# Attention, two mixtures of experts on one core: last tile's scores on TensorE, early bids, and one search round ahead of a phase in place of four

## Chip, core and metric

The kernel runs on 1 core of one Trainium2 chip. Its time is the device time of a run in microseconds (us). Engines: PE is TensorE (PEld its weight loads), DVE VectorE, ACT ScalarE, POOL GpSimd, SP SyncE (it only issues DMAs here).

## What is computed

Three stages follow each other, each on the whole output of the one before (N = 4608 tokens of width D = 512, E = 8 experts, hidden width F = 1024):

```python
kv = einsum('bhsd,bhse->bhde', k, v); out = einsum('bhsd,bhde->bhse', q, kv)   # attention
x  = out / sqrt(mean(out**2) + 1e-6) * g_norm

e_idx = argmax(x @ w_gate)                       # first mixture: one expert per token
for e in range(E):
    m = e_idx == e
    x1[m] = factor[m] * (relu(x[m] @ w1[e]) @ w2[e])

logits = x1 @ w_gate2                            # second mixture: every expert takes cap = N // E = 576 tokens
order = argsort(-logits.flatten())
for idx in order:                                # best (token, expert) pair first
    tok, e = idx // E, idx % E
    if assigned[tok] >= 0 or counts[e] >= cap: continue
    assigned[tok] = e; counts[e] += 1
for e in range(E):
    out[assigned == e] = relu(x1[assigned == e] @ w21[e]) @ w22[e]
```

## The kernel before

**First mixture.** 43 tiles of 128 rows, sorted by expert. A tile takes 24 matmuls of its first layer, 24 of its second, and 12 transposes; every product is made of three (high x high, high x low, low x high, `w_hi`/`w_lo`, `xT_hi`/`xT_lo`, `hT_hi`/`hT_lo`). ACT makes the high parts, DVE the low ones (`rows_low`, `hT_low`, `weights_low`), ACT also scales the tile's rows into `ys` (L906) and stores them to `y_rows` by a DMA. DVE makes the second mixture's logits of a tile in `scores(t)`: eight instructions, one per expert, that multiply the 512 columns by a row of the gate and sum them (L1202). The scores of the last two tiles are made after PE has ended the mixture.

**The choice of the tokens.** The greedy order is computed expert by expert, by `select(kk, u)` on DVE with `search(kk, n)` on PE: 8 selections of 19 steps each. A selection starts with the bids (each token's best score and expert, 43 tiles at once, L1285 to L1292). Then 8 rounds look for a threshold, 4 bits each. Round r is step 2r (DVE compares all scores with 15 thresholds, L1299; PE counts with 44 small matmuls, L773 and L775) and step 2r+1 (DVE `ind`, L1301; one matmul, L778). Step 16 sums up (L781); from it follows the expert (`expert_i`, L1336), and SP loads this expert's weights. Step 17 (`mtot_h`, L784) gives positions, step 18 (`ra`, L787, 43 matmuls) the list: `gat_i`, and last `sca_i` (L1376), on which POOL gathers the rows of the expert's tiles from `y_rows` (L578). The selection ends with an update of `score`, and the next one's bids follow.

**Second mixture.** Eight phases, one per chosen expert, of 5 tiles each (w = 5 kk + tile). PE's program for a tile: first layer in two halves (12 matmuls each), the transposes of the next tile's gathered rows (L723), second layer of the tile before (24 matmuls), transposes of h (L730). After every 6 matmuls lies a point, so a tile has 8 and a phase 40. At 19 of these points (`POINTS`) PE takes a step of a selection that runs ahead, and it waits there until DVE has asked for it. `EARLY` says how many steps of the selection after next lie in a phase: with 8, step 8 of the next phase's selection stands at point 0, its list (18) at point 23, and steps 0 to 7 of the one after at points 28 to 38. The gaps between steps are one list: 1 and 2 points in turn, then 4 (16 to 17) and 7 (17 to 18).

In order on DVE, `ask` puts out a step, then `beside_step` runs the low parts that are due there (`DUTIES`: h for `hT_low`, x for `rows_low`; `LOW_BESIDE`: a piece of `w_lo`), and only then does DVE wait for PE's answer. Selections 2 to 7 stand in a loop on DVE that is passed three times, two selections each; so selections 4 and 6 begin after a return to the loop's head.

Weights: 4 MB per expert, 8 pieces (4 of each layer). SP loads them with two in flight (`load_phase`: piece i waits until piece i-2 has landed), ACT casts `w_hi` once all 8 have landed (`weights_high`, L939), DVE subtracts `w_lo` (L1237). For the next phase ACT casts pieces 0, 1 after tile 3; 2, 3 in tile 4; 4, 5 at its end; 6, 7 in tile 0.

Ahead of the first phase PE runs the 19 steps of selection 0 and then steps 0 to 7 of selection 1, and only then the transposes of the first gathered rows (L723).

## Time and profile before

| | |
|---|---|
| median of 3 runs | 1497.14 us (1497.01 to 1498.32) |
| the profiled execution | 1500.03 us, of which the span from first to last instruction is 1498.2 us |
| mean granted TensorE clock | 0.938 |
| PE matmul / weight load | 1315.6 us (88%) / 1084.6 us (72%) |
| DVE / ACT / POOL | 974.1 us (65%) / 441.3 us (29%) / 397.5 us (27%) |
| PE in 40 slices of 37.5 us | 5988718898999999999993169999999999999997 |
| PE clock | 9989858999999999999996569999999999999999 |

Busy tenths are read by place: the 22nd and 23rd slice (786 to 861 us) are where the choice of selection 0 runs and PE shows 3 and 1; from the 25th on the second mixture shows 9 throughout. A busy PE says little in the second mixture; what counts are the idle times just before its search steps, which a row shows in square brackets with what ended them.

### The profile page before, as it was taken

How to read it: one execution, taken by the hardware profiler on the slowest of the kernel's cores; microseconds unless marked ns; L12 is line 12 of the kernel's file. 1: busy time of each engine (PE TensorE's matmuls, PEld its weight loads, DVE VectorE, ACT ScalarE, POOL GpSimd, SP SyncE). 2: the span in 40 equal slices, each digit the busy share in tenths (PEclk: the TensorE clock that was granted, in tenths of full speed). 3: DMA queues.
4: the chain of work that ended last, by engine and by line, in shares of the span. 5: the costliest groups of instructions: out<-in, count | busy, mean ns of one | idle time of the engine just before them, and what ended most of it. 6: DMA issues, size and time to landing. Idle time of an engine off the chain costs nothing.

```text
span 1498.2 us, 26945 instructions
## 1 busy us (share of the span) xinstructions
PE 1315.6 (88%) x9724; PEld 1084.6 (72%) x9724; DVE 974.1 (65%) x2214; ACT 441.3 (29%) x784; POOL 397.5 (27%) x324
## 2 busy tenths in 40 slices
PE   5988718898999999999993169999999999999997
PEld 5877616786888888888882157878777777787885
DVE  1566793677567677776667768585758585767420
ACT  1655522122222222222220032423232323233431
POOL 1244426747616172480000001111111111111110
PEclk9989858999999999999996569999999999999999
DMA  9999128694514143241100304040404132222310
GB/s 218 253 271 289 57 45 297 220 352 154 156 43 155 42 157 106 89 146 49 43 22 15 124 18 148 30 152 30 145 30 132 50 117 65 82 93 84 104 32 18
DMA packets 71168, 173.48 MB, mean 116 GB/s; under 512 B 11624, under 2 KB 30136, under 8 KB 70400
## 3 DMA queue, kind: packets, MB, share of 16 engines
q1 hardware_dynamic: 46576, 108.61, 24.8%
q0 software_dynamic: 12368, 40.92, 8.6%
q10 hardware_dynamic: 12096, 22.19, 4.7%
q8 instruction: 87, 1.43, 0.4%
q14 instruction: 41, 0.34, 0.1%
HBM read 130.47 MB, written 41.23 MB: 115 GB/s over the span
## 4 chain that ended last, share of the span: by engine, by line
PE 67%; DVE 16%; DMA 6%; issue 5%; POOL 5%; ACT 1%; SPq 0%; DVEq 0%; POOLq 0%; ACTq 0%
PE bank L687 50%; PE bank L775 5%; PE bank L730 4%; POOL w_lo L524 3%; PE o_ps L648 2%; DMA xst<-x_rows,tok_i 2%; DMA x_sorted<-xst 1%; DMA v_sb<-in_v 1%; PE kv_ps L614 1%; POOL w_hi L522 1%; DMA w_sb<-in_moe_w 1%; PE bank L723 1%; PE bank L716 1%; DVE xrow L1052 1%; PE qt_ps L636 1%
## 5 line engine op out<-in xcount | busy, mean ns | idle before, releaser
L1202 DVE SCALAR_TENSOR_TENSOR bank<-bank,factor,wg2b 128x512 f32<-128x512 f32 x344 | 260.6, 758 | 10.8
L1189 DVE TENSOR_TENSOR hT_lo<-bank,hT_hi 128x512 fp32r<-128x512 f32 x166 | 107.0, 685 | 194.0 <-ACT hT_hi L932 185.0
L899 ACT ACTIVATE h<-bank 128x512 f32<-128x512 f32 x166 | 99.2, 598 | 356.8 <-PE bank L687 335.7
L687 PE MATMUL bank<-w_hi,xT_hi 128*128 (+1 forms) x664 | 193.1, 413 | 10.7 <-POOL w_lo L524 6.4
L687 PE MATMUL bank<-w_lo,xT_hi 128*128 (+1 forms) x664 | 190.6, 403 | 0.4 <-DVE w_lo L1237 0.4
L687 PE MATMUL bank<-w_hi,hT_hi 128*128 (+1 forms) x664 | 180.8, 411 | 6.2 <-DVE score L1205 3.3
L687 PE MATMUL bank<-w_hi,xT_lo 128*128 (+1 forms) x664 | 182.9, 397 | 0.0
L578 POOL DMA_INDIRECT xg<-y_rows,gat_i x40 | 41.6, 1040 | 502.3 <-DVE sca_i L1376 283.1
L687 PE MATMUL bank<-w_lo,hT_hi 128*128 (+1 forms) x664 | 173.4, 402 | 0.0
L687 PE MATMUL bank<-w_hi,hT_lo 128*128 (+1 forms) x664 | 171.0, 398 | 0.0
L687 PEld LDWEIGHTS bank<-w_hi,xT_lo 128*128 128x128 f32 x664 | 125.6, 189 | 30.5 <-issue 0.2
L687 PEld LDWEIGHTS bank<-w_lo,hT_hi 128*128 128x128 f32 x664 | 125.9, 191 | 29.4
L687 PEld LDWEIGHTS bank<-w_hi,hT_lo 128*128 128x128 f32 x664 | 124.2, 189 | 29.1
L687 PEld LDWEIGHTS bank<-w_hi,xT_hi 128*128 128x128 f32 x664 | 120.1, 193 | 33.8 <-issue 12.4
L687 PEld LDWEIGHTS bank<-w_lo,xT_hi 128*128 128x128 f32 x664 | 123.9, 191 | 28.0 <-DVE w_lo L1237 0.9
L687 PEld LDWEIGHTS bank<-w_hi,hT_hi 128*128 128x128 f32 x664 | 119.1, 191 | 28.2 <-issue 6.2
L524 POOL TENSOR_TENSOR w_lo<-w_sb,w_hi 128x1024 fp32r<-128x1024 f32 x56 | 134.3, 2398 | 4.5
L522 POOL CAST w_hi<-w_sb 128x1024 fp32r<-128x1024 f32 x56 | 58.3, 1041 | 183.0 <-DMA w_sb<-in_moe_w 183.0
L585 POOL DMA_INDIRECT out<-y,sca_i x40 | 44.8, 1120 | 230.2 <-ACT y L927 228.1
L1183 DVE TENSOR_TENSOR xT_lo<-bank,xT_hi 128x512 fp32r<-128x512 f32 x83 | 57.2, 690 | 72.6 <-ACT xT_hi L917 71.3
L932 ACT ACTIVATE hT_hi<-bank 128x512 fp32r<-128x512 f32 x166 | 90.8, 598 | 45.6 <-PE bank L730 33.7
L906 ACT ACTIVATE y<-bank,factor 128x512 f32<-128x512 f32 x43 | 29.5, 687 | 218.4 <-PE bank L687 193.5
(238 smaller groups left out, 1803.1 us busy)
## 6 DMA issues: line engine op xcount, KB each, us to landing
w_sb<-in_moe_w SPq DMA_DIRECT2D x112, 512.0 KB, 5.0
y_rows<-y ACTq DMA_DIRECT2D x43, 256.0 KB
x_sorted<-xst SPq DMA_DIRECT2D x41, 260.0 KB
xg<-x_sorted ACTq DMA_DIRECT2D x41, 260.0 KB
k_sb<-in_k SPq DMA_DIRECT2D x16, 576.0 KB, 15.5
...
```

The source lines that it names most:

```text
L522: pool.tensor_copy(w_hi[:, 1 - e % 2, cols(i)], w_sb[:, e % 2, cols(i)]).then_inc(s_phi, 1)
L524: pool.tensor_tensor(w_lo[:, e % 2, cols(i)], w_sb[:, e % 2, cols(i)], w_hi[:, 1 - e % 2, cols(i)].bitcast(F32), ALU.subtract).then_inc(s_ ...
L578: pool.indirect_dma_start(out=xgs[w % 2][:, 0:DM], out_offset=None, in_=y_rows[:, :], in_offset=bass.IndirectOffsetOnAxis(ap=gat_i[:, w:w ...
L585: pool.indirect_dma_start(out=out[:, :], out_offset=bass.IndirectOffsetOnAxis(ap=sca_i[0:rows, w:w + 1], axis=0), in_=ys[w % 2][0:rows, :] ...
L687: mm = pe.matmul(ps, a[:, i % chunks, :], b[:, i % chunks, cols], start=(i == 0), stop=(i == 3 * chunks - 1))
L730: mm = pe.transpose(th_ps[half][:, i * P:(i + 1) * P], h[:, half * 4 + i:F:FC], ident[:, :])
L775: mm = pe.matmul(cps[:, 0:NTH], bid[:, g, :], cmp[:, g, :], start=False, stop=(g == T1 - 1))
L899: act.activation(h[:, half * HALF:(half + 1) * HALF], h_ps[half][:, :], ACT.Relu).then_inc(s_h, 1)
L932: act.activation(hT_hi[:, half * 4:(half + 1) * 4, :].rearrange("p a b -> p (a b)"), th_ps[half][:, :], ACT.Copy).then_inc(s_hT, 1)
L1183: dve.tensor_tensor(xT_lo[:, :, :].rearrange("p a b -> p (a b)"), tx_ps[:, :], xT_hi[:, :, :].rearrange("p a b -> p (a b)").bitcast(F32), ...
L1189: dve.tensor_tensor(hT_lo[:, half * 4:(half + 1) * 4, :].rearrange("p a b -> p (a b)"), th_ps[half][:, :], hT_hi[:, half * 4:(half + 1) * ...
L1202: ch.link(dve.scalar_tensor_tensor(out=prod_ps[:, :], in0=y1_ps[t % 2][:, :], scalar=factor[:, t:t + 1], in1=wg2b[:, e, :], op0=ALU.mult, ...
```

## The change

- `EARLY` is 2 in place of 8. The points move by six steps: in a phase, step 2 of the next phase's selection is at point 0, step 16 at 21, 17 at 25, the list at 32, and steps 0 and 1 of the selection after next at 37 and 38.
- Ahead of the first phase PE runs no step of selection 1. All of its 19 steps stand inside phase 0, at points of their own (`FIRST`, with their own duties).
- `w_lo` of pieces 0 and 1 of the next phase are made right behind its list (`behind_list`), the others beside steps 0, 1, 3, 4, 5, 6. For the first phase: pieces 0 to 3 and the first rows' low part behind the list, pieces 4 to 7 beside steps 0 to 3.
- SP no longer waits between pieces: all 8 of an expert are in flight together.
- The last tile's scores: PE turns its rows (4 transposes), ACT copies them, PE multiplies them by `wg2_sb` (4 matmuls), DVE caps the result.
- Bids and first comparison of tiles 0 to 39 are made on DVE inside the first mixture (at its tile 41); of tiles 40 to 42 after it. Some small set-up moves to tile 39. For this `a3`, `cmp` and others get room of their own; `taken` is copied, not cleared and added to, in selection 0.

```diff
-    EARLY = 8
+    EARLY = 2
...
+    FIRST = [3, 4, 6, 7, 9, 10, 11, 12, 14, 15, 16, 17, 19, 20, 22, 23, 25, 29, 34]
...
-    LOW_BESIDE = [EARLY - 4, EARLY - 3, EARLY - 2, EARLY - 1, EARLY + 4, EARLY + 5, EARLY + 6, EARLY + 7]
+    LOW_BEHIND_LIST = (0, 1)
+    LOW_BESIDE = {0: 2, 1: 3, 3: 4, 4: 5, 5: 6, 6: 7}
+    FIRST_LOW_BEHIND_LIST = (0, 1, 2, 3)
+    FIRST_LOW_BESIDE = {0: 4, 1: 5, 2: 6, 3: 7}
...
                 for i in range(PIECES):
-                    wait_pos(sp, s_wp[i % 2], (kk * (PIECES // 2) + i // 2) * 16)
-                    alone(sp)
                     sp.dma_start(w_sb[:, u, i * w_piece:(i + 1) * w_piece], ...
...
+            pe.wait_ge(s_y, T1)
+            for c in range(KC):
+                mm = pe.transpose(tx_ps[:, c * P:(c + 1) * P], ys[(T1 - 1) % 2][:, c * P:(c + 1) * P], ident[:, :])
+            mm.then_inc(s_yt, 1)
+            pe.wait_ge(s_ytc, 1)
+            for c in range(KC):
+                mm = pe.matmul(th_ps[0][:, 0:E], h[:, c * P:(c + 1) * P], wg2_sb[:, c, :], start=(c == 0), stop=(c == KC - 1))
+            mm.then_inc(s_ysc, 1)
...
             for n in range(STEPS):
                 search(0, n)
-            for n in range(EARLY):
-                search(1, n)
             y_rows_in(0, 0, 0)
...
-            for t in range(T1 + 2):
+            for t in range(T1 + 1):
                 if t > 2:
                     scores(t - 2)
...
+                if t == T1 - 2:
+                    dve.wait_ge(s_sc, T1 - 3)
+                    dve.wait_ge(s_clear, 1)
+                    bid_on(known)
+                    ch.inc(compare(known, thr0[:, 0, :]))
+            dve.wait_ge(s_ysc, 1)
+            dve.wait_ge(s_sc, T1 - 1)
+            link(dve.tensor_scalar(score[:, T1 - 1, :], th_ps[0][:, 0:E], cap_v[:, T1 - 1:T1], None, ALU.min))
...
                 dve.scalar_tensor_tensor(out=sca_i[:, bass.ds(kk * T2, T2)], ...).then_inc(s_list, 1)
+                behind_list(kk, u)
```

Where this moves instructions, in three places. The first is PE's program between the list of selection 0 (`ra,ohb`) and the first layer of the second mixture (`xT_hi`). Before:

```order
3581 L787 MATMUL bank<-ra,ohb 128x20 x43
3582 L773 MATMUL bank<-ones_h,room_n 128x15
3583 L775 MATMUL bank<-cmp,bid 128x15 x43
3584 L778 MATMUL bank<-ind,ones_h 128x15
...
3592 L775 MATMUL bank<-cmp,bid 128x15 x43
3593 L778 MATMUL bank<-ind,ones_h 128x15
3594 L723 MATMUL bank<-ident,xg 128x128 x4
3595 L687 MATMUL bank<-w_hi,xT_hi 128x512 x4
```

The same place now:

```order
3583 L813 MATMUL bank<-ra,ohb 128x20 x43
3584 L739 MATMUL bank<-ident,xg 128x128 x4
3585 L703 MATMUL bank<-w_hi,xT_hi 128x512 x4
3586 L703 MATMUL bank<-w_lo,xT_hi 128x512 x4
3587 L703 MATMUL bank<-w_hi,xT_lo 128x512 x4
3588 L703 MATMUL bank<-w_hi,xT_hi 128x512 x4
3589 L703 MATMUL bank<-w_lo,xT_hi 128x512 x4
3590 L703 MATMUL bank<-w_hi,xT_lo 128x512 x4
3591 L799 MATMUL bank<-ones_h,room_n 128x15
3592 L801 MATMUL bank<-cmp,bid 128x15 x43
3593 L739 MATMUL bank<-ident,xg 128x128 x4
3594 L804 MATMUL bank<-ind,ones_h 128x15
```

Eight steps of selection 1 no longer stand between the list and the phase; the first of them comes 24 matmuls into it.

The second place is PE's program in phase 1, from the list of the next phase (`ra,ohb`) to step 0 of the selection after next (`ones_h,room_n`). Before:

```order
3738 L787 MATMUL bank<-ra,ohb 128x20 x43
3739 L730 MATMUL bank<-ident,h 128x128 x8
3740 L687 MATMUL bank<-w_hi,xT_hi 128x512 x4
3741 L687 MATMUL bank<-w_lo,xT_hi 128x512 x4
3742 L687 MATMUL bank<-w_hi,xT_lo 128x512 x4
3743 L687 MATMUL bank<-w_hi,xT_hi 128x512 x4
3744 L687 MATMUL bank<-w_lo,xT_hi 128x512 x4
3745 L687 MATMUL bank<-w_hi,xT_lo 128x512 x4
3746 L723 MATMUL bank<-ident,xg 128x128 x4
3747 L687 MATMUL bank<-w_hi,hT_hi 128x512 x6
3748 L773 MATMUL bank<-ones_h,room_n 128x15
```

Now:

```order
3757 L813 MATMUL bank<-ra,ohb 128x20 x43
3758 L703 MATMUL bank<-w_lo,xT_hi 128x512 x2
3759 L703 MATMUL bank<-w_hi,xT_lo 128x512 x4
3760 L703 MATMUL bank<-w_hi,xT_hi 128x512 x4
3761 L703 MATMUL bank<-w_lo,xT_hi 128x512 x4
3762 L703 MATMUL bank<-w_hi,xT_lo 128x512 x4
3763 L739 MATMUL bank<-ident,xg 128x128 x4
3764 L703 MATMUL bank<-w_hi,hT_hi 128x512 x8
3765 L703 MATMUL bank<-w_lo,hT_hi 128x512 x4
3766 L799 MATMUL bank<-ones_h,room_n 128x15
```

Both have 30 matmuls and 4 transposes of rows between the two steps; the 8 transposes of h are no longer among them, and the transposes of rows, which now are those of the next phase's first tile, come 18 matmuls after the list.

The third is DVE's program in the same stretch, from the list to the next selection's first operation. Before:

```order
687 L1376 SCALAR_TENSOR_TENSOR sca_i<-lst 128x5
688 L1379 TENSOR_REDUCE m<-a 128x43
689 L1380 TENSOR_SCALAR m<-m 128x43
690 L1381 TENSOR_SCALAR e<-e 128x8
691 L1382 TENSOR_TENSOR score<-score,m 128x344
692 L1383 TENSOR_TENSOR score<-score,e 128x344
```

Now:

```order
693 L1440 SCALAR_TENSOR_TENSOR sca_i<-lst 128x5
694 L1293 TENSOR_TENSOR w_lo<-w_sb,w_hi 128x1024 x2
695 L1444 TENSOR_REDUCE m<-a 128x43
696 L1445 TENSOR_SCALAR m<-m 128x43
697 L1446 TENSOR_SCALAR e<-e 128x8
698 L1447 TENSOR_TENSOR score<-score,m 128x344
699 L1448 TENSOR_TENSOR score<-score,e 128x344
```

Two pieces of `w_lo` stand between the list and the update of the scores.

## Rows read from the trace of the kernel before

**Rows 1.** Timeline, end of first mixture: start us, us, engine, line, operation [idle before <-releaser]
```profile
786.94 1.29 DVE L1189 TENSOR_TENSOR hT_lo<-bank,hT_hi 128x512 fp32r<-128x512 f32 x2 [3.83 <-ACT hT_hi L932]
793.44 0.69 ACT L906 ACTIVATE y<-bank,factor 128x512 f32<-128x512 f32 x1 [6.05 <-PE bank L687]
794.95 0.23 DVE L1205 TENSOR_SCALAR score<-sc_raw,cap_v 128x8 f32<-128x8 f32 x1
...
803.64 0.49 DVE L1286 TENSOR_REDUCE best<-score 128x43 f32<-128x344 f32 x1
...
807.58 0.20 PE L773 MATMUL bank<-ones_h,room_n 128*128 128x15 f16 x1 [14.18 <-DVE cmp L1299]
```

**Rows 2.** Timeline, selection 0 to the second mixture's first matmuls
```profile
839.58 0.14 DVE L1336 TENSOR_SCALAR expert_i<-sc 1x1 int32<-1x1 f32 x1
856.06 0.17 DVE L1376 SCALAR_TENSOR_TENSOR sca_i<-lst 128x5 int32<-128x5 f32 x1
857.02 1.33 POOL L578 DMA_INDIRECT xg<-y_rows,gat_i  x1 [185.17 <-DVE sca_i L1376]
861.19 5.79 ACT L939 ACTIVATE w_hi<-w_sb 128x1024 fp32r<-128x1024 f32 x6 [67.06 <-SPq L473]
875.41 1.10 PE L723 MATMUL bank<-ident,xg 128*128 128x128 f32 x4
877.28 2.05 PE L687 MATMUL bank<-w_hi,xT_hi 128*128 128x512 f32 x4 [0.78 <-ACT xT_hi L917]
```

**Rows 3.** The gathers of rows, POOL's instruction to landing
```profile
DMA to landing us min/median/max: 3.3/3.4/5.1
```

**Rows 4.** DMA part of the page: weight pieces, KB each, us to landing
```profile
w_sb<-in_moe_w SPq DMA_DIRECT2D x112, 512.0 KB, 5.0
```

**Rows 5.** Engines by stretch; last three: TensorE clock, DMA share, GB/s (4 MB queued at once)
```profile
130.00:135.00 5.00, 5.00 (x54) 4.28 (x53) 2.74 (x5) 2.54 (x7) 0.00 (x0) 0.86 1.08 412
```

**Rows 6.** Timeline, waits and steps inside phase 0
```profile
891.57 0.20 PE L773 MATMUL bank<-ones_h,room_n 128*128 128x15 f16 x1 [3.57 <-DVE cmp L1299]
...
912.58 0.18 PE L784 MATMUL bank<-mtot_h,before_h 128*128 128x1 f16 x1 [0.88 <-DVE mtot_h L1356]
...
922.97 1.25 PE L787 MATMUL bank<-ra,ohb 128*128 128x20 f16 x43
```

**Rows 7.** Timeline, phase 2: list to step 0, with DVE's return to its loop between
```profile
1076.64 1.25 PE L787 MATMUL bank<-ra,ohb 128*128 128x20 f16 x43
...
1078.53 0.17 DVE L1376 SCALAR_TENSOR_TENSOR sca_i<-lst 128x5 f32 x1
...
1084.48 0.16 DVE L1285 TENSOR_SCALAR room_n<-room 1x8 f16<-1x8 f32 x1 [3.96 <-issue]
...
1088.51 0.18 PE L773 MATMUL bank<-ones_h,room_n 128*128 128x15 f16 x1 [2.15 <-DVE cmp L1299]
```

**Rows 8.** Timeline, PE in phase 3: list, transposes of rows, step 0, without a return
```profile
1157.41 1.24 PE L787 MATMUL bank<-ra,ohb 128*128 128x20 f16 x43
...
1165.08 0.63 PE L723 MATMUL bank<-ident,xg 128*128 128x128 f32 x4
1165.47 1.65 PE L687 MATMUL bank<-w_hi,hT_hi 128*128 128x512 f32 x6
1166.96 0.18 PE L773 MATMUL bank<-ones_h,room_n 128*128 128x15 f16 x1
```

**Rows 9.** Timeline, all engines, phase 1: points 4 to 6 of tile 0
```profile
965.63 0.69 DVE L1183 TENSOR_TENSOR xT_lo<-bank,xT_hi 128x512 fp32r<-128x512 f32 x1 [1.72 <-ACT xT_hi L917]
...
966.97 0.83 DVE L1299 TENSOR_TENSOR cmp<-best,thr_i 128x645 f16<-128x645 f32 x1
...
968.45 0.18 PE L773 MATMUL bank<-ones_h,room_n 128*128 128x15 f16 x1
```

**Rows 10.** Timeline, DVE in phase 7: four pieces of w_lo in a row
```profile
1416.01 4.62 DVE L1237 TENSOR_TENSOR w_lo<-w_sb,w_hi 128x1024 fp32r<-128x1024 f32 x4
```

**Rows 11.** Engines by stretch, after the wait of 2.15 us in rows 7; clock third from the end
```profile
1090.20:1093.90 3.70, 3.70 (x11) 2.59 (x10) 1.94 (x9) 0.00 (x0) 0.00 (x0) 0.55 0.00 0
```

More of the change, by code:

```diff
@@ L104, in build @@
     assert all(n != EARLY or ("x", T2 - 1) not in d for n, d in DUTIES.items())
-    LOW_BESIDE = [EARLY - 4, EARLY - 3, EARLY - 2, EARLY - 1, EARLY + 4, EARLY + 5, EARLY + 6, EARLY + 7]
-    PIECES = len(LOW_BESIDE)
+    FIRST = [3, 4, 6, 7, 9, 10, 11, 12, 14, 15, 16, 17, 19, 20, 22, 23, 25, 29, 34]
+    assert len(FIRST) == STEPS and FIRST[-1] < POINTS[-EARLY]
+    FIRST_DUTIES = {n: [] for n in range(STEPS)}
+    for g in range(T2):
+        for kind, due, need in (("h", 8 * g, 8 * g + 5), ("x", 8 * g + 4, 8 * g + 8)):
+            if (kind, g) != ("h", 0) and all((kind, g) not in DUTIES[n] for n in range(EARLY)):
+                p = min(x for x in FIRST if x >= due)
+                assert p <= need
+                FIRST_DUTIES[FIRST.index(p)].append((kind, g))
+    PIECES = 8
+    LOW_BEHIND_LIST = (0, 1)
+    LOW_BESIDE = {0: 2, 1: 3, 3: 4, 4: 5, 5: 6, 6: 7}
+    FIRST_LOW_BEHIND_LIST = (0, 1, 2, 3)
+    FIRST_LOW_BESIDE = {0: 4, 1: 5, 2: 6, 3: 7}
     with ExitStack() as ctx:
@@ L792, in searches @@
             def searches(kk, i):
+                first = isinstance(kk, int) and kk == 0
+                if first and i in FIRST:
+                    search(1, FIRST.index(i))
                 if i in POINTS:
@@ L797, in searches @@
                     ahead = kk + 1 if n < STEPS else kk + 2
-                    if not (isinstance(kk, int) and ahead >= E):
+                    if not (first and ahead == 1) and not (isinstance(kk, int) and ahead >= E):
                         search(ahead, n % STEPS)
@@ L1205, in scores, with bid_on, compare, less_room @@
                 dve.tensor_scalar(score[:, t, :], sc_raw[:, :], cap_v[:, t:t + 1], None, ALU.min).then_inc(s_sc, 1)
+            def bid_on(gs):
+                n = gs.stop - gs.start
+                full = [P, n, E]
+                link(dve.tensor_reduce(best[:, gs], score[:, gs, :], AX, ALU.max))
+                ch.inc(dve.tensor_scalar(m43[:, 1, gs], best[:, gs], -INPLAY, 100.0, ALU.is_lt, ALU.mult))
+                link(dve.tensor_tensor(a3[:, gs, :], score[:, gs, :], best[:, gs].unsqueeze(2).to_broadcast(full), ALU.is_equal))
+                link(dve.tensor_tensor(a3[:, gs, :], a3[:, gs, :], rank8[:, :].unsqueeze(1).to_broadcast(full), ALU.mult))
+                link(dve.tensor_reduce(m43[:, 0, gs], a3[:, gs, :], AX, ALU.max))
+                link(dve.tensor_tensor(m43[:, 0, gs], m43[:, 0, gs], m43[:, 1, gs], ALU.add))
+                link(dve.tensor_tensor(bid[:, gs, 0:E], a3[:, gs, :], m43[:, 0, gs].unsqueeze(2).to_broadcast(full), ALU.is_equal))
+            def compare(gs, thr):
+                full = [P, gs.stop - gs.start, NTH]
+                return dve.tensor_tensor(cmp[:, gs, :], best[:, gs].unsqueeze(2).to_broadcast(full),
+                                         thr.bitcast(F32).unsqueeze(1).to_broadcast(full), ALU.is_ge)
+            def less_room():
+                ch.inc(dve.tensor_scalar(room_n[0:1, 0:E], room[0:1, :], -1.0, None, ALU.mult))
+            known = slice(0, T1 - 3)
+            rest = slice(T1 - 3, T1)
             factor_kept(0)
@@ L1238, in weights_low, with duties @@
                                   ALU.subtract).then_inc(s_wlo, 1)
-            def duties(kk, u, n):
+            def duties(kk, u, n, table):
                 fixed = isinstance(kk, int)
-                for kind, g in DUTIES[n]:
+                for kind, g in table[n]:
                     tile = kk * T2 + g
@@ L1250, in beside_step, with behind_list @@
             def beside_step(kk, u, n):
-                if isinstance(kk, int) and kk == 0:
+                fixed = isinstance(kk, int)
+                if fixed and kk == 0:
                     return
-                if n == EARLY and isinstance(kk, int) and kk == 1:
-                    rows_low(T1)
-                if n >= EARLY:
-                    duties(kk - 1, 1 - u, n)
-                elif not (isinstance(kk, int) and kk == 1):
-                    duties(kk - 2, u, n)
-                if n in LOW_BESIDE:
-                    weights_low(kk - 1, 1 - u, LOW_BESIDE.index(n))
+                if fixed and kk == 1:
+                    duties(0, 0, n, FIRST_DUTIES)
+                    if n in FIRST_LOW_BESIDE:
+                        weights_low(0, 0, FIRST_LOW_BESIDE[n])
+                    return
+                if n >= EARLY:
+                    duties(kk - 1, 1 - u, n, DUTIES)
+                else:
+                    duties(kk - 2, u, n, DUTIES)
+                if n in LOW_BESIDE:
+                    weights_low(kk - 1, 1 - u, LOW_BESIDE[n])
+            def behind_list(kk, u):
+                first = isinstance(kk, int) and kk == 0
+                for i in FIRST_LOW_BEHIND_LIST if first else LOW_BEHIND_LIST:
+                    weights_low(kk, u, i)
+                if first:
+                    rows_low(T1)
             def select(kk, u):
```

103 lines of the change are left out of this document (54 added, 49 removed).

## The prediction

> **What bounds the kernel now.** I read the page's slices first: PE is full in the second mixture and nearly empty from 794 to 875 us. Then the timeline of that gap, engine by engine, and then the timeline of one phase, looking only at PE's search steps and at what stands in brackets before them.
>
> In the gap everything hangs on DVE. ACT has the last tile's rows at 794.1 (793.44 + 0.69), DVE begins the last tile's scores only after 794.95 + 0.23, makes the bids from 803.64, and PE's first search step comes at 807.58, after 14.18 us of waiting [rows 1]. Selection 0 then names its expert at 839.58 and has its list at 856.06. The weights are down and ACT casts them from 861.19, the rows are gathered by POOL at 857.02, yet PE turns them only at 875.41, because the steps of selection 1 stand in between, and the first matmul is at 877.28 [rows 2]. So both transfers are early, and the steps are the bound: if these go, gather and weights are next.
>
> In a phase PE is the bound and DVE's chain shows only in places: 0.88 us at step 17, 2.15 us at step 0 where DVE has gone back to the head of its loop (3.96 us idle, ended by issue), and none at step 0 of phase 3, where there was no return [rows 6 to 8]. These steps are where the moved order decides.
>
> **The gap: what goes.** (a) The first search step. From ys at 794.1 the new path is 4 transposes (at most the 1.10 of the 4 slow ones in rows 2), a copy of 512 columns on ACT (at most the 0.69 of rows 1), and 4 matmuls of 8 columns, not in the trace: above zero, at most another 1.10. With a hand-over of about 0.1 each that is 795.9 to 797.4; I take 796.7, nearer the upper end because PE's clock is falling there. DVE has by then ended tile 41's scores (795.2). Then eight operations on three tiles and a comparison, about 0.2 each like the smallest in rows 1 and 2 (0.14 to 0.23): 1.8 us. First step at 798.6, 9.0 earlier (8.2 to 9.8). The bids of 40 tiles cost no more than the 3.9 us from 803.64 to 807.5, and DVE idles 3.83 us before the low part of the last tile's h [rows 1]; they lie in that idle time. Were it used up, PE's second layer of tile 42 would start late by the rest, some tenths.
>
> (b) Selection 0 itself keeps its steps; the copy of `taken` saves 0.1 to 0.4. List at 847.0 (856.06 - 9.1), gather at 847.9.
>
> (c) What is late next. Rows: 3.3 to 5.1 us to landing, mostly 3.4 [rows 3]; POOL's first instruction is longer by 0.4 than the later ones, so 3.7: 851.6. From PE's transposes to its first matmul it takes 1.87 (875.41 to 877.28), so the first matmul is at 853.5, 23.8 us earlier (22.4 to 24.2). Weights: the expert is known at 830.6, and all must be down 5.8 us (ACT's casts) before the transposes end at 852.7, so the load may take 16.3 us. Now it takes 21.6 (839.58 to 861.19), with two pieces in flight of 5.0 us each [rows 4]. With 4 MB queued at once the trace shows 412 GB/s at a full DMA share [rows 5]: 4.19 MB in 10.2, and what a piece needs above its own 1.3 us, 3.7, once: 13.9 us. This fits. If the load gained nothing, the start would come 5.3 later.
>
> **Phase 0: what it costs.** 19 + 2 steps in place of 11 + 8: one more of the long kind, 1.2 us [rows 6]. Waits, against the present ones:
> - Points 4 and 6 of tile 0, with no second layer between. DVE waits there for ACT's xT_hi as now (3.57 us) [rows 6], then makes one piece of w_lo more, 1.15 (a quarter of 4.62) [rows 10], and a threshold with two more small operations: +1.5.
> - Step 17: 0.88 now. Beside step 16 stands a pair of hT_lo (1.29) in place of one xT_lo (0.69), and 4 transposes in place of 8 lie on PE's side: +1.0.
> - The list: PE now takes 10.4 us from step 17 to it without a wait (912.58 to 922.97), five points in place of seven take 2.8 off (6 matmuls are 1.4 to 1.5, rows 8). DVE's chain is at most 10.4, less 0.6 for a shorter duty. So the wait is 0 to 1.7; I take 1.0.
> - After the list at point 34 come only 18 matmuls and 4 transposes until step 0 of selection 2: 5.8 us with the list. DVE needs 10.2 (next part): +4.4, most of it already at the transposes, which wait for the gather.
> - TensorE's clock after such waits: behind the 2.15 us wait it is granted 0.55 (so mostly its lower level, 1.2 GHz) for 3.7 us, which costs 1.6 [rows 11]. I take 0.9 here, since part of the slow stretch lies in the next wait.
>
> Together +10.0 (6 to 13).
>
> **Phases 1 to 6: what it costs.** From the list's start to step 0 PE takes 9.55 (1157.41 to 1166.96); 8 transposes of h are no longer in it, twice the 0.4 of four (1165.08 to 1165.47): 8.75 [rows 8]. DVE takes 1088.51 - 1076.64 - 3.96 = 7.9 without a return [rows 7], and with two pieces of w_lo 10.2. The margin of 1.6 turns into a wait of 1.5. That holds in phases 1, 3 and 5 (+4.4). In phases 2 and 4 DVE returns to its loop's head; there is no margin to use, and the wait grows by 2.3 + 0.8 = 3.1 each (+6.2). The gather: `sca_i` 1.9 after the list, POOL 0.4 to 1.0 later, landing 3.4: 5.7 to 6.3, against PE at 8.75 - 2.9 - 0.4 = 5.5. It lies inside the wait for step 0, except in phase 6, which has no selection after next: +0.4.
>
> Point 4 of tile 0: DVE ends its comparison at 967.80, PE comes at 968.45 [rows 9]. Piece 6 of w_lo now stands before that comparison, 1.15 for a margin of 0.65: +0.5, in six phases +3.0. The other steps keep the duties they had or have two points to hide one piece. The weights: from step 16 (point 21) to where DVE first needs a cast piece I count 11 points, the transposes between and the wait at step 17, some 21 us, less 2.1 to the expert and 1.0 for the cast: the load has 17.9, and takes 13.9. Waits at steps 16 and 17 stay, since their distances do.
>
> Together +14.0 (9 to 19).
>
> **Sum.** -23.8 + 10.0 + 14.0 = +0.2 on the profiled execution's 1500.0, whose span is 1498.2. That execution lies 2.9 above the median of the runs; on the median's scale 1497.1 + 0.2 = 1497.3.
>
> **Rivals.**
> 1. PE comes to its steps later than the count of matmuls says (a step costs more around it than its own matmuls), so DVE's chain is better covered. With 0.8 more of cover at each place: the six waits at point 6 vanish (-3.0), the three at step 0 and phase 0's list and step 17 lose 0.8 each (-4.0): 1490.3. For it: the second layer's 6 matmuls next to a step take 1.49 and not 1.4 (rows 8). Against it: that is 0.1, and the wait after a return is measured, not counted.
> 2. Slower: the clock. Two waits now lie close together behind each list (gather, step 0), beside a list that is 43 tiny matmuls. If this makes the clock fall as in rows 11, each of phases 1 to 5 loses 1.6 (in 2 and 4 it falls now too, the longer wait costs perhaps 0.8 more there), and phase 0 another 1.6: 3 x 1.6 + 2 x 0.8 + 1.6 = +8.0: 1505.3. It decides where the 0.3 and 1.2 us together count like one of 2.15. Against it: PE's waits of 0.88 leave no trace in the clock.
>
> The Trainium skill (TensorE: Matmul & The Clock Gate, "HAM oscillation: how this bites in real kernels") says that waits for data which return in every stretch of work let the clock drop each time, and that the stretch after each then runs at half rate. By that rule it would be this rival's time; rows 11 show it for one wait, no row here for two short ones.
> 3. Slower: the load gains nothing from being queued at once, 21.6 us. Then +5.3 at the start, some 4 in phase 0, and 3.7 past its 17.9 in phases 1 to 5: +28, so 1525. Against it stands rows 5.
> 4. The change does its part in the gap only, because the gather or casts gate the start later than I think: each microsecond there is one in the time; this is within the ranges.
>
> **Chances.** The forecast case 0.52, with 1493 to 1502 of its own; rival 1 0.22; rival 2 0.20; rival 3 0.06. A measurement tells 0.2% (3.0 us) from no change, so faster is below 1494.1 and slower above 1500.1. The first case gives faster 0.10, same 0.31, slower 0.11; rival 1 faster 0.20, same 0.02; rival 2 slower 0.18, same 0.02; rival 3 slower. Faster 0.30, same 0.35, slower 0.35. From rival 1 with its own error to rival 2 with its own: 1488 to 1508; rival 3 and the far ends are left out.
>
> **What would show it.** First search step near 798.6; PE's first matmul of the second mixture near 853.5, and ACT's casts ending before it; phase 1 starting some 14 us earlier than now; a period of phases 1, 3 and 5 longer by 2.0, of 2 and 4 by 3.6. Waits on PE: for `cmp` at step 0 1.5 and 5.4, for the gathered rows 0.3 or none, for `cmp` at point 6 0.5. I am wrong if the first matmul is later than 856, if waits on `w_lo` or on ACT's casts show in phases 1 to 6, if step 0 finds DVE ready, or if the clock is under 1.0 in phases 1, 3 or 5.

## Result, and the profile after

| | before | changed |
|---|---|---|
| median of 6 runs of each | 1497.73 us (1496.92 to 1504.13) | 1511.11 us (1507.85 to 1513.87) |
| ratio of the means | | 1.0077 (95%: 1.0052 to 1.0103) |
| a second set (30 and 8 runs) | 1500.04 us | 1510.44 us, ratio 1.0072 (1.0049 to 1.0095) |
| profiled execution: time, span | 1500.03, 1498.2 us | 1510.30, 1508.5 us |

The change makes the kernel 0.7% to 0.8% slower, some 11 us by the ratios. 1497.3 us had been forecast, and the range ended at 1508.

I read the new trace against the moment at which ScalarE has the last tile's rows, since the two executions reach it at different times: 793.44 us before [rows 1], 796.96 now. The engines at the end of the first mixture (start, duration, operation, in brackets the idle time before it and what ended it):

```profile
796.96 0.69 ACT L933 ACTIVATE y<-bank,factor 128x512 f32<-128x512 f32 x1 [6.05 <-PE bank L703]
797.70 0.66 PE L783 MATMUL bank<-ident,y 128*128 128x128 f32 x4 [0.78 <-ACT y L933]
798.39 0.60 ACT L1003 ACTIVATE h<-bank 128x512 f32<-128x512 f32 x1 [0.75 <-PE bank L783]
799.04 1.06 PE L787 MATMUL bank<-wg_sb,h 128*128 128x8 f32 x8 [0.69 <-ACT h L1003]
800.14 0.22 DVE L1287 TENSOR_SCALAR score<-bank,cap_v 128x8 f32<-128x8 f32 x1 [1.44 <-PE bank L787]
802.00 0.19 PE L799 MATMUL bank<-ones_h,room_n 128*128 128x15 f16 x1 [1.90 <-DVE cmp L1249]
```

The first search step is 5.04 us behind the rows, where it was 14.14: 9.1 earlier, as forecast (9.0). Then the start of the second mixture:

```profile
833.98 0.14 DVE L1397 TENSOR_SCALAR expert_i<-sc 1x1 int32<-1x1 f32 x1
848.05 5.79 ACT L966 ACTIVATE w_hi<-w_sb 128x1024 fp32r<-128x1024 f32 x6 [49.05 <-SPq L489]
851.24 1.20 POOL L594 DMA_INDIRECT xg<-y_rows,gat_i  x1 [176.00 <-DVE sca_i L1440]
854.81 1.13 PE L739 MATMUL bank<-ident,xg 128*128 128x128 f32 x4 [4.99 <-DMA xg<-y_rows,gat_i]
```

ScalarE's casts begin 14.07 us behind the expert's name (forecast 13.9), where it was 21.6 [rows 2]; they end at 853.84. TensorE waits for the gather alone, and its first matmul is at 856.72, or 59.76 behind the rows of the last tile, where it was 83.84: 24.1 us gained, 23.8 forecast. (The forecast's sign of being wrong, a first matmul later than 856, is met only because this profile's first mixture ends 3.5 us later.) All this is lost again, and more, inside the phases. Their lengths, from the row transposes of tile 1 of one phase to those of the next, in us (so column 0 runs from inside phase 0 to inside phase 1; the list of the next phase's rows and the steps of the selections behind it lie in it):

| phase | 0 | 1 | 2 | 3 | 4 | 5 | 6 |
|---|---|---|---|---|---|---|---|
| before | 76.3 | 76.9 | 80.6 | 77.8 | 80.1 | 76.9 | 69.6 |
| changed | 89.1 | 79.0 | 84.0 | 80.0 | 83.8 | 79.0 | 75.0 |
| changed, second profile | 89.1 | 79.0 | 84.0 | 80.0 | 83.9 | 79.0 | 75.0 |

TensorE's longest waits in phase 0: at point 6 of tile 0, at step 17, at the list (step 18), and for the gathered rows behind the list:

```profile
871.81 0.20 PE L799 MATMUL bank<-ones_h,room_n 128*128 128x15 f16 x1 [5.14 <-DVE cmp L1249]
921.81 0.18 PE L810 MATMUL bank<-mtot_h,before_h 128*128 128x1 f16 x1 [1.88 <-DVE mtot_h L1420]
930.86 1.24 PE L813 MATMUL bank<-ra,ohb 128*128 128x20 f16 x43 [0.86 <-DVE ra L1433]
937.08 1.13 PE L739 MATMUL bank<-ident,xg 128*128 128x128 f32 x4 [3.49 <-DMA xg<-y_rows,gat_i]
```

Behind the list in the steady phases, the first pair in phase 1, then in phase 2, where VectorE returns to its loop's head:

```profile
1017.17 0.74 PE L739 MATMUL bank<-ident,xg 128*128 128x128 f32 x4 [1.04 <-DMA xg<-y_rows,gat_i]
1020.92 0.18 PE L799 MATMUL bank<-ones_h,room_n 128*128 128x15 f16 x1 [0.21 <-DVE cmp L1249]
1103.43 0.18 PE L799 MATMUL bank<-ones_h,room_n 128*128 128x15 f16 x1 [3.54 <-DVE cmp L1249]
```

The gather is awaited in every phase up to 6. The granted clock (the column behind POOL's) is 1.00 throughout phases 1, 3, 5 and 6, its upper level; in phases 2 and 4 it falls behind the waits of 3.54 and 3.41 us, as it did there before behind 2.15 [rows 11] and 1.57:

```profile
1014.00:1024.00 10.00, 8.75 (x79) 6.63 (x78) 9.62 (x21) 2.98 (x4) 4.62 (x5) 1.00 0.42 133
1103.43:1107.20 3.77, 3.77 (x50) 2.94 (x50) 2.89 (x4) 0.00 (x0) 0.00 (x0) 0.62 0.00 0
```

Around phase 0 it is low three times: until 862.02, since the choice of selection 0 left TensorE nearly idle, and again around the 5.14 us and behind the 3.49 us:

```profile
856.72:861.97 5.25, 5.25 (x12) 4.09 (x13) 4.94 (x14) 0.00 (x0) 0.44 (x1) 0.50 0.20 53
871.81:879.77 7.96, 7.69 (x65) 6.41 (x66) 4.96 (x10) 1.19 (x2) 0.00 (x0) 0.54 0.01 2
937.08:941.96 4.88, 4.88 (x16) 3.85 (x17) 4.67 (x11) 0.60 (x1) 2.18 (x3) 0.65 0.57 181
```

### The profile page after: what moved, and what is told of

Its sections match the earlier page's. It is cut to its first block, busy times and chain, and to the rows that moved or that the text cites. A ratio compares the mean times of both kernels' runs of the same rounds, so it can differ in the third digit from the quotient of the medians.

```text
span 1508.5 us, 26877 instructions
## 1 busy us (share of the span) xinstructions
PE 1326.3 (88%) x9736; PEld 1089.2 (72%) x9736; DVE 969.9 (64%) x2205; ACT 442.5 (29%) x785; POOL 399.4 (26%) x324
## 3 DMA queue, kind: packets, MB, share of 16 engines
q1 hardware_dynamic: 46576, 108.61, 23.8%
## 4 chain that ended last, share of the span: by engine, by line
PE 63%; DVE 17%; DMA 6%; issue 6%; POOL 5%; ACT 2%; SPq 0%; DVEq 0%; POOLq 0%; ACTq 0%
PE bank L703 47%; PE bank L801 4%; PE bank L746 4%; POOL w_lo L540 3%; PE o_ps L664 2%; DMA xst<-x_rows,tok_i 2%; PE kv_ps L630 1%; DMA v_sb<-in_v 1%; POOL xst L566 1%; DVE cmp L1249 1%; POOL w_hi L538 1%; DMA x_sorted<-xst 1%; DVE xrow L1081 1%; PE bank L732 1%; DMA w_sb<-in_moe_w 1%
## 5 line engine op out<-in xcount | busy, mean ns | idle before, releaser
L1231 DVE SCALAR_TENSOR_TENSOR bank<-bank,factor,wg2b 128x512 f32<-128x512 f32 x336 | 254.5, 758 | 10.4
L594 POOL DMA_INDIRECT xg<-y_rows,gat_i x40 | 45.3, 1133 | 539.2 <-DVE sca_i L1440 408.1
L703 PEld LDWEIGHTS bank<-w_hi,xT_hi 128*128 128x128 f32 x664 | 119.3, 192 | 31.2 <-issue 10.2
```

The source lines that it names most:

```text
L594: pool.indirect_dma_start(out=xgs[w % 2][:, 0:DM], out_offset=None, in_=y_rows[:, :], in_offset=bass.IndirectOffsetOnAxis(ap=gat_i[:, w:w ...
L703: mm = pe.matmul(ps, a[:, i % chunks, :], b[:, i % chunks, cols], start=(i == 0), stop=(i == 3 * chunks - 1))
L1231: ch.link(dve.scalar_tensor_tensor(out=prod_ps[:, :], in0=y1_ps[t % 2][:, :], scalar=factor[:, t:t + 1], in1=wg2b[:, e, :], op0=ALU.mult, ...
```

## The experiments

Each was timed in one set of rounds with the kernel before, and its ratio is to that. Profiles differ by up to 9 us in when the first mixture ends, so lengths of phases are read as in the table above; there they repeat within 0.4 us as long as the clock falls at the same places. One fall is worth about 1.6 us, as experiment 3 shows.

**1. The last tile's part alone** (`last_tile`): the kernel before, with the scores on TensorE, the early bids and the memory order they need.

```diff
+            act.activation(h[:, 0:DM], tx_ps[:, :], ACT.Copy).then_inc(s_ytc, 1)
...
+                    bid_on(known)
```

> The kernel before, with only one part of the change: the last tile's scores on TensorE, and bids and first comparison of 40 tiles inside the first mixture (with the memory order that this needs). EARLY stays 8, SP's waits stay. Theory: the change is a good part and a bad part. Read against the end of the first mixture, the gap gave back 24.1 us (as forecast) and phases 1 to 5 cost 13.5 (forecast 13.2), but phase 0 cost 12.1 (forecast 10.0) and phase 6 cost 5.3 (forecast 0.9), because the six steps of selection 7 that left phase 5 stand in phase 6. The part tried here is 9.1 of the 24.1: first search step 9 us after the rows of the last tile instead of 18, the first matmul of the second mixture near 868.3 instead of 877.3, all waits in the phases as before: 1488.6 us. Rival: the new memory order or the set-up inside the mixture is what made the changed kernel reach its first mixture 5.8 us and leave it 3.5 us later: then the same offset shows here before 240 us, and the time is 1492 to 1494. Second rival: the bids inside the mixture hold up the second layer of tile 42 by a microsecond or more.

1490.45 us, ratio 0.9928 (0.9904 to 0.9951). The first step is as near the rows as in the changed kernel:

```profile
795.13 0.66 PE L771 MATMUL bank<-ident,y 128*128 128x128 f32 x4 [0.78 <-ACT y L920]
799.44 0.19 PE L787 MATMUL bank<-ones_h,room_n 128*128 128x15 f16 x1 [1.91 <-DVE cmp L1236]
```

All phases have the lengths of before (76.1, 76.9, 81.0, 77.6, 80.2, 76.8, 69.6), and the last phase begins 9.4 us nearer to the last tile's rows, so this part is worth its 9 us in full. Its list of the first mixture's tiles came at 204.0 us, 4 later than before, and still the kernel is faster by 10.8. Neither rival (the memory order, bids that hold up tile 42) shows.

**2. The moved steps alone** (`steps`): the changed kernel with that part taken back.

```diff
-            for t in range(T1 + 1):
+            for t in range(T1 + 2):
...
-                if first:
-                    bid_on(rest)
-                else:
-                    less_room()
-                    bid_on(every)
+                less_room()
+                bid_on(every)
```

> The changed kernel without that part: last tile's scores on VectorE, all bids after the mixture, memory order as before. EARLY is 2, selection 1 lies in phase 0, SP does not wait between pieces. Theory: against the kernel before the gap gains 15, phase 0 loses 12, phases 1 to 5 13.5, phase 6 5.3: +16, so 1513.5 us; phase 6 has 17 steps on PE where before has 11. By the rival of the memory order the first mixture begins at the time of the kernel before (229.3 us for the first turned rows), by chance it may lie anywhere from 229 to 235. If the parts of the change did not add up, the time would be under 1510.

1518.24 us, ratio 1.0124 (1.0095 to 1.0153), some 5 us above what was expected. Tile 1 of phase 0 comes 15.1 us earlier than before, phases 0 to 6 are longer by 10.7, 2.4, 4.3, 2.3, 4.2, 2.3 and 5.1: 16.4 us lost in all. The two parts add up (16.4 lost, 9.4 gained, against 6.8 lost by the whole change); moving the steps is what costs.

**3. Pieces in flight together** (`queue_only`, `queue_back`): SP's waits taken from the kernel before, and put back into the changed one.

```diff
                 for i in range(PIECES):
-                    wait_pos(sp, s_wp[i % 2], (kk * (PIECES // 2) + i // 2) * 16)
-                    alone(sp)
```

> The kernel before, with only SP's waits between the pieces taken away: all 8 pieces of an expert's weights in flight together. Theory: the load takes 14 us in place of 21.6 but nothing waits for it, so 1497.7, within 2 us. Rival: the burst of 4 MB at once collides with gathers, stores and scatters; then gathered rows land later than 3.4 us or y stores hold up ACT, and the time is over 1500.

1501.5 us, ratio 1.0013 (0.9994 to 1.0033), 0.9 above the 1500.6 of the kernel before in the same set: nothing, as expected. Its trace shows one thing by the way. In phase 2 TensorE waits 2.15 us at step 0, as it did before, but here the clock stays up:

```profile
1092.70 0.18 PE L771 MATMUL bank<-ones_h,room_n 128*128 128x15 f16 x1 [2.15 <-DVE cmp L1297]
1094.38 1.09 PE L685 MATMUL bank<-w_lo,hT_hi 128*128 128x512 f32 x4
```

The kernel before has 1.58 for such matmuls:

```profile
1088.51 0.18 PE L773 MATMUL bank<-ones_h,room_n 128*128 128x15 f16 x1 [2.15 <-DVE cmp L1299]
1090.18 1.58 PE L687 MATMUL bank<-w_lo,hT_hi 128*128 128x512 f32 x4
```

Phase 2 takes 79.1 in place of 80.6 and phase 4 78.7 in place of 80.1, with the same waits to 0.3 us. So the same wait can let the clock fall or not, and the fall itself costs about 1.6 us.

> The changed kernel with SP's waits between pieces put back. The forecast held that the load then takes 21.6 us, ends 5.3 us too late for the start, some 4 too late in phase 0, and 3.7 past its 17.9 in phases 1 to 5, 28 us in all (1539). Theory now: the start's 2 to 6 us are real since casts and gather end close together there (casts from 848.05, gather awaited until 854.8), the later ones show as waits for w_hi or w_lo of 1 to 4 us each: 1520 to 1539. Rival: DVE's own work hides the later load, and only the start shows: 1513 to 1517. It also gives a second look at where the first mixture starts with the new memory order.

1541.02 us, ratio 1.0265 (1.0236 to 1.0295). The load takes 22.0 us (832.90 to 854.93; 21.6 in the kernel before), and the first matmul waits for ScalarE:

```profile
832.90 0.14 DVE L1399 TENSOR_SCALAR expert_i<-sc 1x1 int32<-1x1 f32 x1
854.93 5.79 ACT L968 ACTIVATE w_hi<-w_sb 128x1024 fp32r<-128x1024 f32 x6 [57.03 <-SPq L491]
861.34 2.04 PE L705 MATMUL bank<-w_hi,xT_hi 128*128 128x512 f32 x4 [4.62 <-ACT xT_hi L946]
```

Phase 0 is 5.4 longer than in the changed kernel, phases 1 to 5 by 3.9 to 5.2 each. TensorE's waits at the comparisons (`cmp`) grow from 16.2 to 39.7 us in all, the longest to 8.3, and the clock, which did not fall in phases 1, 3 and 5, is low for 3.4 to 6.8 us in each. So with the old load the new order costs some 30 us more.

**4. The changed kernel again** (`after_again`).

> The changed kernel once more, unaltered. In the four kernels of the first set the list of the first mixture's tiles came at 201.7 to 204.0 us (before 199.7, changed 205.5), with the old memory order as with the new, while every stretch behind the end of the first mixture repeated within 0.3 us. Theory: the difference of the two profiles ahead of the first mixture is chance; read from the last second layer of the first mixture the end lies 6.8 us later than before (634.1 to 640.8 us behind it for the row transposes of tile 1 of phase 7), and the ratio comes to between 1.004 and 1.008. Rival: the first set-up and attention of the changed kernel are slower in truth: the tile list again at 205 us or later, ratio 1.008 to 1.01.

Ratio 1.0072. The list of the first mixture's tiles came at 202.1 us (205.5 in the first profile) and the lengths of all phases repeated (table above). Over the profiles it came at 199.7 to 203.1 us with the old memory order (4 profiles) and at 202.1 to 205.6 with the new (10). The same kernel differs by 3.4, so most of this is chance; whether the new order adds a microsecond or two is not settled.

**5. Three more long steps in phase 6** (`phase6_more`), in the kernel before.

```diff
+                    for _ in range(2 if more else 1):    # selection 7, steps 8, 10, 12
                         pe.matmul(cps[:, 0:NTH], room_n[:, :], ones_h[:, 0:NTH], ...
```

> The kernel before, with the 44 matmuls of selection 7's steps 8, 10 and 12 made twice in phase 6 (the same sums again; the short steps between are not doubled). It is the price of three more long steps on TensorE in the one phase that has 11 steps in place of 19. Theory: phase 6 is bound by TensorE there and each long step costs its own 1.1 to 1.25 us, so phase 6 is 3.3 to 3.8 us longer and the whole +3.5 us; this is most of the 5.3 which phase 6 costs in the changed kernel with its six more steps, where the forecast had 0.9. Rival: TensorE waits for VectorE in phase 6, the steps lie in that wait and cost nothing; then the 5.3 come from waits, and this run shows under 1 us.

1508.41 us, ratio 1.0053 (1.0032 to 1.0074). Tile 1 of phase 6 comes 2.2 us later after that of phase 5 (the first two of them), and phase 7's another 1.1 later: 3.4 us, 1.1 for each. The steps are not hidden. (The ratio says 5 to 11 us; the 3.4 is what the traces show.)

**6. EARLY = 4** (`early4`, `early4q`): on the kernel of experiment 1, with one number changed, and again without SP's waits.

```diff
-    EARLY = 8
+    EARLY = 4
```

> The last tile's part of the change on the kernel before, and EARLY = 4 in place of 8, with nothing else: four steps (two rounds) of selection 1 stay ahead of phase 0, w_lo's pieces stay at the same points, since the order only turns by two whole rounds of 3 points. Against the kernel with the last tile's part alone (1490.4): gap -9.2 (four steps of VectorE at 2.3 each), phase 6 +3.4 (it gets 15 steps in place of 11, by the 5.3 that six cost in the changed kernel). If the steady phases keep their 1.6 of waits, 1484.6 us. Step 16 stands 6 points later, at 18, so with two pieces in flight the load (21.6 us) ends only some 3 us before ScalarE's casts of pieces 0 and 1: rival 1 says this is late in some phases, waits on ScalarE's casts of 1 to 3 us in each, 1490 to 1500; at the start the load would be about 1 us late too. Rival 2: fewer steps ahead of a phase cost in every phase as in the changed kernel (2.0 to 3.4), then 1498.

> As the run before it, and all 8 pieces of an expert's weights in flight together. Theory: the load has 7 us more to spare; if the two-in-flight load is late in EARLY = 4, this one is faster by that, and stands at 1484 to 1486; if it was not late, both are the same. The rival that fewer steps ahead of a phase cost in every phase gives 1497 here as well.

1495.77 us and 1496.58 us, ratios 0.9973 (0.9952 to 0.9994) and 0.9974 (0.9955 to 0.9993): 5 us slower than experiment 1, not 6 faster, and the load has no part in it. The traces show 2.4 us of these 5. Against `last_tile` the gap is 6.9 us shorter (expected 9.2, as four times the mean of 2.3 a step; but that mean holds the wait of 6.5 us before step 0, which stays). Phase 6 is 3.5 longer (expected 3.4), and phases 0 to 5 cost 0.6 to 1.9 each, 5.8 in all. TensorE's waits at steps 17 and 16 over the second mixture (engine, line, releaser: us in total, times, longest), in `last_tile`:

```profile
PE bank L798 <- DVE mtot_h L1396: 7.2, 7, 1.1
PE bank L795 <- DVE sums_h L1361: 3.6, 7, 0.5
```

and in `early4`:

```profile
PE bank L798 <- DVE mtot_h L1396: 8.9, 7, 1.4
PE bank L795 <- DVE sums_h L1361: 6.6, 7, 0.9
```

Steps 16 and 17 now meet other matmuls and transposes between their points, and each is late by 0.1 to 0.4 more. In phases 0 to 5 all waits of TensorE together are 5.7 us longer, which is the whole of the 5.8: 3.8 at steps 16 and 17, 0.7 at step 0 behind the returns to the loop's head, and 1.2 in pauses in phase 3 that no other engine ended. My expectation that a turned order leaves the waits alone was wrong.

**7. Another table for phase 0** (`first_later`), in the changed kernel.

```diff
-    FIRST = [3, 4, 6, 7, 9, 10, 11, 12, 14, 15, ...
+    FIRST = [3, 4, 8, 9, 10, 11, 12, 13, 14, 15, ...
```

> The changed kernel with another table for phase 0 alone: steps 2 to 7 of selection 1 at points 8 to 13 in place of 6, 7, 9, 10, 11, 12, so that TensorE does not stand at point 6 of tile 0 (where nothing but other points follows) but goes on with the transposes of h and the first layer of tile 1. Theory: phase 0 cost 12.1 in place of the forecast 10.0 because TensorE's clock was low for 2.7 us of time and not 0.9, half of it behind the wait of 5.14 us at point 6. This run takes the wait away and the slow stretch behind it: 5.1 less a few tenths and 1.4, phase 0 shorter by 5 to 6.5, the time 1504 to 1505. Rival: VectorE's chain bounds phase 0 as a whole; then the wait only moves to later steps and phase 0 keeps its length within 1.5 us, 1509 to 1511.

1506.08 us, ratio 1.0032 (1.0014 to 1.0049). Phase 0 takes 85.4 in place of 89.1. The wait of 5.14 becomes one of 2.12 (at point 8) and one of 0.36, 2.7 of the 3.7 gained; the clock is low for 6.8 us there in place of 13.7, and I put the rest to that. Less than I expected, and more than the rival allowed.

**8. The two pieces of w_lo moved from the list to steps 0 and 1** (`low_moved`), in the changed kernel.

```diff
-    LOW_BEHIND_LIST = (0, 1)
-    LOW_BESIDE = {0: 2, 1: 3, 3: 4, 4: 5, 5: 6, 6: 7}
+    LOW_BEHIND_LIST = ()
+    LOW_BESIDE = {0: (0, 1), 1: (2, 3), 3: (4,), 4: (5,), 5: (6,), 6: (7,)}
```

> The changed kernel with the two pieces of w_lo that stand right behind each list from selection 1 on put beside steps 0 and 1 instead (two pieces beside each). VectorE does the same work, but the bids and step 0 come 2.3 us earlier. Theory, as in the forecast: these pieces are what TensorE waits for at step 0: 3.4 to 3.5 us in phases 2 and 4 fall to about 1.2, 0.2 to 0.3 in phases 1, 3 and 5 to none, and the wait for the gathered rows (0.9 to 1.0) stays, since no piece stands in its way. The wait moves to step 1 where two pieces lie now beside step 0: 1 to 2.3 us in each phase. In all within 3 us of the changed kernel, 1507 to 1513. Rival: it is the gather and the clock behind it that cost the phases, then waits at step 0 hardly change.

1499.73 us, ratio 0.9999 (0.9979 to 1.0019): this alone takes back all that the change had lost. Phases 0 to 6 take 85.5, 78.2, 81.7, 79.5, 81.7, 78.2, 74.4, 10.7 less in sum than in the changed kernel. The waits at step 0 fall, in phases 2 and 4 by less than expected (3.54 to 1.95 and 3.41 to 2.56, expected 1.2), in phases 1, 3 and 5 to 0.16 and less. None appears at step 1, and the wait for the gather falls too, which I had excluded. In sum TensorE's waits are 8.2 us shorter in phases 0 to 6; the other 2.5 lies nearly all in phase 0, where the clock is low for half as long. Phase 1 in `low_moved`:

```profile
1007.62 0.18 DVE L1435 COPY lst<-bank 128x20 f32<-128x20 f32 x1 [0.97 <-PE bank L813]
1008.67 0.97 POOL L594 DMA_INDIRECT xg<-y_rows,gat_i  x1 [32.48 <-DVE sca_i L1440]
1012.11 0.75 PE L739 MATMUL bank<-ident,xg 128*128 128x128 f32 x4 [0.24 <-DMA xg<-y_rows,gat_i]
```

and in the changed kernel:

```profile
1011.88 0.18 DVE L1435 COPY lst<-bank 128x20 f32<-128x20 f32 x1 [0.97 <-PE bank L813]
1012.62 2.36 DVE L1293 TENSOR_TENSOR w_lo<-w_sb,w_hi 128x1024 fp32r<-128x1024 f32 x2
1012.94 1.75 POOL L594 DMA_INDIRECT xg<-y_rows,gat_i  x1 [32.46 <-DVE sca_i L1440]
```

The gather's instruction on POOL takes 0.97 us alone and 1.75 beside the two subtractions. The 0.78 more is what TensorE waits longer (1.04 against 0.24). In phase 0 it is 1.72 against 0.98; the wait falls there from 3.49 to 2.72, and the stretch behind it runs at 1.00 and not 0.65:

```profile
934.27:938.00 3.73, 3.73 (x30) 3.01 (x30) 3.59 (x7) 0.82 (x2) 2.71 (x3) 1.00 0.52 177
```

The Trainium skill (SBUF — State Buffer, "SBUF: two separate sides") says that VectorE and GpSimd share a pair of ports, that an instruction holds them to its end, and that a VectorE operation with two inputs in SBUF does so against one of GpSimd that reads SBUF. The subtraction has two such inputs and the gather reads its indices there. The trace agrees for POOL's side: the first subtraction ends at 1013.84 (it begins at 1012.62 and takes 1.22) and the gather at 1014.69, 0.85 us later. It is 0.84 to 0.85 in each of phases 0 to 6, and 0.84 too where, in `low_moved`, the third gather begins 0.58 us after a comparison, which also reads two operands in SBUF:

```profile
1013.39 0.83 DVE L1249 TENSOR_TENSOR cmp<-best,thr 128x645 f16<-128x645 f32 x1
1013.97 1.09 POOL L594 DMA_INDIRECT xg<-y_rows,gat_i  x1 [0.30 <-issue]
```

VectorE's side does not show it: the second subtraction begins at 1013.76, before the gather ends, and takes its usual 1.22.

**9. Steps of phase 0 later, with EARLY = 8** (`first_points`), on the kernel of experiment 1.

```diff
+    FIRST = [0, 1, 3, 4, 8, 9, 10, 11, 13, 17, 24]    # steps 8 to 18, phase 0 alone
...
```

> The kernel before with the last tile's part, EARLY = 8, and only in phase 0 the steps 12 to 18 of selection 1 at points 8, 9, 10, 11, 13, 17 and 24 in place of 6, 7, 9, 10, 12, 16 and 23: TensorE waits 3.57 us for VectorE at point 6 of tile 0 there, and no work lies between points 4 and 7. Theory: the wait of 3.57 and 0.27, and the slow clock behind it (1.95 for 8 transposes in place of 1.1, 1.70 for 4 matmuls in place of 1.1), go: -4 to -5.3 against the last tile's part alone, 1485 to 1486.5. Rival: steps at four points in a row come faster than VectorE makes them (4.3 us for a round against 2.8 of TensorE's and a list of 43 tiny matmuls), so the wait comes back at points 9 to 13: -1.5 or less, 1489 to 1490.5.

1489.0 us, ratio 0.992 (0.9892 to 0.9948). Phase 0 takes 74.1 in place of 76.1, a gain between what the theory (4 or more) and the rival (1.5 or less) had. The 3.57 became 0.36, 0.55, 0.20 and, at step 16, 1.20 (0.52 before): most of the wait came back in smaller pieces. The clock is low no longer in phase 0. From experiment 1 the timing cannot tell this run.

**10. VectorE's loop written out** (`unrolled`), on top of 9.

```diff
-            with dve.Fori(1, E // 2) as j:
...
-                for u in range(2):
-                    select(j * 2 + u, u)
+            for kk in range(2, E):
+                select(kk, kk % 2)
```

> The run before it, and VectorE's program of selections 2 to 7 written out instead of a loop of three passes. Theory: VectorE's idle 3.96 us at the loop's head, which shows as the wait for step 0 in phases 2 and 4 (2.5 and 1.9 us in the run of the last tile's part, and the slow clock of 1.6 behind the longer one), is the way back to the head alone: phases 2 and 4 get as long as 1 and 3, -3.5 and -2.9, together -6.4: 1479 to 1480. Rival: the way back to the head costs nothing more than reading new instructions, which straight code must do as well; then pauses of the same size show elsewhere on VectorE and the time stays.

1482.21 us, ratio 0.9878 (0.9852 to 0.9905), the fastest of all and faster than both kernels of this case. Phases 1 to 6 take 76.6, 76.6, 77.6, 76.6, 76.6 and 69.5: the long phases are gone. VectorE at the same instruction, in `last_tile` and in `unrolled`:

```profile
1076.10 0.16 DVE L1240 TENSOR_SCALAR room_n<-room 1x8 f16<-1x8 f32 x1 [4.29 <-issue]
```

```profile
1066.16 0.16 DVE L1246 TENSOR_SCALAR room_n<-room 1x8 f16<-1x8 f32 x1
```

No pause of this kind stands elsewhere in `unrolled` (none above 1.5 us on VectorE in the second mixture), so it belongs to the way back. It was worth 3.5 and 3.3 us in phases 2 and 4: the waits of 1.7 us that it made at step 0 and, behind each, one fall of the clock.

## Why the prediction was wrong

**The gap: right.** 9.1 at the first step (forecast 9.0), load 14.1 (13.9), start -24.1 (-23.8), and in experiment 3 the old load cost 5.7 at the start (5.3).

**Phases 1 to 5: right in sum.** Without phase 6 the forecast had 13.1: 2.0 in phases 1, 3, 5 and 3.6 in 2 and 4. Measured 2.0, 3.4, 2.2, 3.8 and 2.1, 13.5. The waits at point 6 are 0.66 and 0.40 (forecast 0.5), step 17 stayed at 1.0. The forecast split the two waits behind the list wrongly: in phases 1, 3 and 5 it is 0.9 to 1.0 for the gather (0.3 or none) and 0.2 to 0.3 for step 0 (1.5). It had put two subtractions beside POOL's gather and given them no price on POOL. Experiment 8 shows that price, 0.78. And part of the agreement is luck: TensorE's waits account for 1.5 to 1.7 of the 2.1 in phases 1, 3 and 5; the other 0.5 lies in the wide matmuls, which take longer from start to start; the forecast did not have it, and no run explains it.

**Phase 0: mis-sized, but inside its range.** Read from the rows of the last tile it gave back 12.0, forecast 10.0. The terms: point 6 of tile 0 3.57 + 1.5 (measured 5.14), step 17 0.88 + 1.0 (1.88), the list 1.0 (0.86), all good. (For the list, the forecast's own numbers, 10.4 - 0.6 against 10.4 - 2.8, allow 0 to 2.2 and not 0 to 1.7.) The wait behind the list is 3.49 at the gather and none at step 0, where 4.4 was forecast. The term that was mis-sized is the clock, 0.9. Where the kernel before runs the first 12 matmuls of tile 1 in 3.4 us of start-to-start time (894.83 to 898.24), the changed one takes 4.7 (875.07 to 879.77), and after the list 8 matmuls take 3.32 in place of about 2.1: 1.3 + 1.2 = 2.5, with 0.4 for the slow transposes 2.9. With the waits (1.6 more at point 6, 1.0, 0.9, 3.5, and 0.3 less in the small ones) and 1.2 for one more long step this makes 10.8 of the 12.0; the rest stays open. Experiments 7 and 8 each shorten one of these waits, and phase 0 with it by 3.7 and 3.6 (in 8, 1.3 of these fall at tile 1, where that kernel does the same as the changed one; there the clock came back after 6.8 us and not after 10.2, for which I have no cause).

**Phase 6: the step that failed.** "... except in phase 6, which has no selection after next: +0.4", with 0.5 for point 6: 0.9. Measured 5.3. The forecast put the steps that phase 6 gains at nothing. Phase 6 has one selection on TensorE, and with EARLY = 8 it had 8 of its steps behind it: 11 stand in the phase. With EARLY = 2 there are 17. The sum of steps over the kernel is fixed, 8 selections of 19. 8 left the gap, 2 came to phase 0, and I never asked where the other 6 went. The traces have them: between the marks of the table (busy time and, in brackets, the number of instructions), first the matmul that opens each long step, before (L773) and changed (L799), then the one matmul of each short step (L778 and L804):

```profile
1355.81:1425.45 69.64, 0.37 (x2) 0.19 (x2) 1.00 0.31 97
1360.76:1435.73 74.97, 0.92 (x5) 0.48 (x5) 1.00 0.26 90
1355.81:1425.45 69.64, 0.55 (x3) 0.29 (x3) 1.00 0.31 97
1360.76:1435.73 74.97, 1.10 (x6) 0.57 (x6) 1.00 0.26 90
```

Three long steps at 1.1 (experiment 5) and three short ones at 0.04, as the trace shows from start to start, are 3.5; the gather is 0.9, point 6 0.7, and a wait of 0.44 for `w_lo` of before is gone: 4.7 of the 5.3. The other 0.6 lies in transposes and wide matmuls that take longer, as in phases 1 to 5, and stays open. Experiment 6 shows it from the other side: 4 steps lengthen phase 6 by 3.5 us, of which 0.8 are longer waits at steps 16 and 17.

**Sum.** -24.1 + 12.0 + 13.5 + 5.3 = +6.8 between the last tile's rows and the last phase, where the forecast had +0.2; 4.4 of the 6.6 between them is phase 6 and 2.0 phase 0; phases 1 to 5 add 0.4 and the gap takes 0.3 off. The intervals of the two ratios reach from 7.4 to 15.4 us, all of it above 6.8. The rest, some 4 us of the 11, is not in the second mixture. In these two profiles 3.5 us lie before the end of the first one, but that stretch differs by up to 9 us between the profiles of these kernels; I can't tell whether any of it is the change's. Experiment 1, with the same code in that stretch, is faster by 10.8 us where its second mixture gains 9.4, and gives no sign of it.

**The rivals.** Better cover (1): no, the waits at point 6 are there. The clock (2): wrong by its mechanism, since two short waits (1.04 and 0.21) leave it at 1.00 in phases 1, 3 and 5, though its time, 1505.3, came nearer than mine. Its doubt was still in place: in experiment 3 one wait of 2.15 us lets the clock fall in one profile and not in the other. The load (3): refuted, and experiment 3 shows that its price was put too low for phases 1 to 5 (4.8 each, not 3.7).
